# A retention layer and two feed-forward layers on one core: GpSimd's differences one form at a time, sums of x on VectorE, products of a round in groups of five and two

### What is the reference?

```python
for t in range(S):
    state = gamma[None, :, None, None] * state + np.einsum('bhd,bhe->bhde', k[:, :, t], v[:, :, t])
    y[:, :, t] = scale * np.einsum('bhd,bhde->bhe', q[:, :, t], state)
...
h = x @ w_in                                      # layer 0
g = np.maximum(h, 0.0) + np.log1p(np.exp(-np.abs(h)))
x = g @ w_out
...
h = x @ w_in                                      # layer 1
g = h * np.clip(h + 3.0, 0.0, 6.0) / 6.0
out = g @ w_out
```

### What does the change do?

- GpSimd's sums of x (`combine_x`) are gone. In layer 0 VectorE makes t1, t2 and t3 chunk by chunk in the last four retention chunks, reading c from PSUM, and t4 in one piece later; in layer 1 it makes them in four pieces beside block 0's steps.
- GpSimd's lo parts of the weights' forms are seven subtractions of 128x256 each instead of three (of two forms, one, and four).
- ScalarE's and VectorE's fourth activation unit of a round is moved behind the start of the next round, behind the copy of the first product (P1); ScalarE's hi parts of the weights' sums go right after those of the plain forms; VectorE's lo parts of w_out and the units of a round change places.
- The linear parts of the third and fourth unit of a round are written straight to `g_c`, no longer over `lin`.
- TensorE takes five products, a second matmul, two products, a second matmul; before it was three and four.

```diff
+        def linear(p, k):
+            return lin[:, k, :] if k < 2 else g_c[:, 2 * p + 3 - k, :]
...
-            def combine_x(layer):
-                if layer == 0:
-                    pool.wait_ge(x_hi_ready, CHUNKS)
-                else:
-                    pool.wait_ge(acc_free, NTB * KC)
-                    pool.wait_ge(acted, layer * UNITS)
-                b1, b2 = raw_b[:, first_k, :], raw_b[:, last_k, :]
-                c1, c2 = raw_c[:, first_k, :], raw_c[:, last_k, :]
-                t1, t2, t3, t4 = raw_t
-                pool.tensor_tensor(t1, c1, b1, ALU.subtract).then_inc(t_ready, 1)
-                pool.wait_ge(t_ready, 4 * layer + 1)
-                pool.tensor_tensor(t2, c2, t1, ALU.subtract).then_inc(t_ready, 1)
-                pool.tensor_tensor(t3, c2, c1, ALU.subtract).then_inc(t_ready, 1)
-                pool.wait_ge(t_ready, 4 * layer + 2)
-                pool.tensor_tensor(t4, t2, b2, ALU.subtract).then_inc(t_ready, 1)
-
...
-                pool.wait_ge(form_w_hi_ready, 3 * n + 1)
-                hi, lo = form_slot(p, 0, 2)
-                pool.tensor_tensor(lo, staged(job)[:, 0:2 * FORM], hi, ALU.subtract)
-                pool.wait_ge(form_w_hi_ready, 3 * n + 2)
-                hi, lo = form_slot(p, 2, 3)
-                pool.tensor_tensor(lo, a22, hi, ALU.subtract)
-                pool.wait_ge(form_w_hi_ready, 3 * n + 3)
-                hi, lo = form_slot(p, 3, 7)
-                pool.tensor_tensor(lo, sums[:, :, :].rearrange("p s n -> p (s n)"), hi, ALU.subtract
-                                   ).then_inc(form_w_ready, 1)
+
+                for i, (raw, hi_count) in enumerate(((a11, 1), (a12, 1), (a22, 2), (s1, 3), (s2, 3), (s3, 3), (s4, 3))):
+                    pool.wait_ge(form_w_hi_ready, 3 * n + hi_count)
+                    hi, lo = form_slot(p, i, i + 1)
+                    last = pool.tensor_tensor(lo, raw, hi, ALU.subtract)
+                last.then_inc(form_w_ready, 1)
...
             for layer in range(LAYERS):
-                combine_x(layer)
                 for p in range(ROUNDS):
                     combine_w(layer, p)
...
             def round_form(layer, i):
                 if i == 0:
                     act.wait_ge(*((acc_free, NTB * KC) if layer else (x_hi_ready, CHUNKS)))
-                if 2 <= i < 6:
-                    act.wait_ge(t_ready, 4 * layer + (2, 3, 4, 1)[i - 2])
+                if i == 2:
+                    act.wait_ge(t_ready, (layer + 1) * (FIRST + 1))
                 act.activation(forms[i][0][:, :, :], form_source[i], ACT.Copy).then_inc(form_x_hi_ready, 1)
...
                     last = p == ROUNDS - 1
                     copy_p1(layer, p)
+                    if p:
+                        round_step(layer, p - 1, 3)
+                    round_step(layer, p, 0)
                     if not last:
                         round_w(layer, p + 1)
-                    round_step(layer, p, 0)
+                        round_w_sums(layer, p + 1)
                     if p == 0:
                         evacuate(layer, 0)
                     if last:
                         split_out_hi(layer, 2, 0)
                     else:
-                        round_w_sums(layer, p + 1)
                         split_out_hi(layer, 1, p + 1)
-                    for k in range(1, 4):
-                        round_step(layer, p, k)
+                    round_step(layer, p, 1)
+                    round_step(layer, p, 2)
+                round_step(layer, ROUNDS - 1, 3)
                 evacuate(layer, 1)
...
+            def difference(to, a, b):
+                return dve.tensor_tensor(to, a, b, ALU.subtract)
+
+            def chunk_of_sums(g):
+
+                n = g - 2 * FIRST
+                tokens = slice(n * C, (n + 1) * C)
+                c = y(g).rearrange("p (a i) -> p a i", a=PAIRS)
+                t1, t2, t3, _ = (t[:, :, tokens] for t in raw_t)
+                dve.wait_ge(x_hi_ready, g + 1)
+                difference(t1, c[:, first_k, :], raw_b[:, first_k, tokens]).then_inc(t_link, 1)
+                dve.wait_ge(t_link, n + 1)
+                difference(t2, c[:, last_k, :], t1)
+                difference(t3, c[:, last_k, :], raw_c[:, first_k, tokens]).then_inc(t_ready, 1)
+
+            def fourth_sum(layer):
+                dve.wait_ge(t_ready, layer * (FIRST + 1) + FIRST)
+                difference(raw_t[3], raw_t[1], raw_b[:, last_k, :]).then_inc(t_ready, 1)
+
+            def sum_of_x(layer, i):
+                if i == 0:
+                    dve.wait_ge(acc_free, NTB * KC)
+                    difference(raw_t[0], raw_c[:, first_k, :], raw_b[:, first_k, :]).then_inc(t_ready, 1)
+                elif i == 1:
+                    dve.wait_ge(t_ready, layer * (FIRST + 1) + 1)
+                    difference(raw_t[1], raw_c[:, last_k, :], raw_t[0]).then_inc(t_ready, 1)
+                else:
+                    difference(raw_t[2], raw_c[:, last_k, :], raw_c[:, first_k, :]).then_inc(t_ready, 2)
...
                 dve.wait_ge(p1_ready, layer * ROUNDS + p + 1)
                 sum_products(layer, p, 1, c11(p), product(p, 1), u2(p), ALU.add, None)
                 sum_products(layer, p, 2, u2(p), product(p, 2), u2(p), ALU.add, None)
-                finish_b(layer, p, 0)
+                if p:
+                    round_finish(layer, p - 1, 3)
+                round_finish(layer, p, 0)
                 split_b(layer, p, 0)
+                sum_products(layer, p, 3, u3(p), product(p, 3), u2(p), ALU.add, 2)
+                sum_products(layer, p, 4, c21(p), u3(p), product(p, 4), ALU.subtract, 3)
                 if p == 0 and layer == 0:
                     evacuate_a()
+                sum_products(layer, p, 5, u2(p), product(p, 5), u2(p), ALU.add, None)
+                sum_products(layer, p, None, u3(p), product(p, 5), u3(p), ALU.add, None)
+                round_finish(layer, p, 1)
+                sum_products(layer, p, 6, u2(p), product(p, 6), u2(p), ALU.add, 5)
+                split_b(layer, p, 1)
                 if last:
                     split_out_lo(layer, 2, 0)
+                    split_c(layer, 0)
                 else:
                     split_out_lo(layer, 1, p + 1)
-                sum_products(layer, p, 3, u3(p), product(p, 3), u2(p), ALU.add, 2)
-                sum_products(layer, p, 4, c21(p), u3(p), product(p, 4), ALU.subtract, 3)
-                sum_products(layer, p, 5, u2(p), product(p, 5), u2(p), ALU.add, None)
-                sum_products(layer, p, None, u3(p), product(p, 5), u3(p), ALU.add, None)
-                finish_b(layer, p, 1)
-                sum_products(layer, p, 6, u2(p), product(p, 6), u2(p), ALU.add, 5)
-                split_b(layer, p, 1)
-                finish_c(layer, p, 2)
+                round_finish(layer, p, 2)
                 if last:
-                    split_c(layer, 0)
-                finish_c(layer, p, 3)
+                    round_finish(layer, p, 3)
...
                         renew_state(g)
+                    if layer == 0 and 2 * FIRST <= g < CHUNKS:
+                        chunk_of_sums(g)
                     step(layer, f + 2)
+                    if layer and 2 <= f < 5:
+                        sum_of_x(layer, f - 2)
+                    if f == NF - 2 - PRODUCTS:
+                        fourth_sum(layer)
                     if f >= NF - 2 - PRODUCTS:
                         rest_of_form(layer, f - (NF - 2 - PRODUCTS))
...
                     pe.wait_ge(x_hi_ready, g)
+                    if g > 2 * FIRST:
+                        pe.wait_ge(t_ready, g - 2 * FIRST)
...
                 for p in range(ROUNDS):
-                    for i in range(3):
+                    for i in range(5):
                         to_product(layer, p, i)
                     if p == 0:
                         to_model(layer, 0, NF - 1)
                     else:
                         to_model(layer, 1, 2 * p - 1)
-                    for i in range(3, PRODUCTS):
+                    for i in range(5, PRODUCTS):
                         to_product(layer, p, i)
                     to_model(layer, 1, 2 * p)
```

More of the change, by code:

```diff
@@ L118, in retention_ffn_kernel @@
             table = sb("table", [P, T_WIDTH], at=att)
-            sb("gap", [P, 500 + KC * TB], at=att)
+            sb("gap", [P, 5616], at=att)
             aged = sb("aged", [P, PAIRS, 2 * D], at=att)
@@ L215, in retention_ffn_kernel @@
         form_w_ready = sem("form_w_ready")
+        t_link = sem("t_link")
         t_ready = sem("t_ready")
@@ L528, in round_form, with activate @@
                     act.wait_ge(*((acc_free, NTB * KC) if layer else (x_hi_ready, CHUNKS)))
-                if 2 <= i < 6:
-                    act.wait_ge(t_ready, 4 * layer + (2, 3, 4, 1)[i - 2])
+                if i == 2:
+                    act.wait_ge(t_ready, (layer + 1) * (FIRST + 1))
                 act.activation(forms[i][0][:, :, :], form_source[i], ACT.Copy).then_inc(form_x_hi_ready, 1)
```

(26 more changed lines are left out.)

### What does the profiler show before the change?

One profiled execution on the slowest core, in us unless ns is written; L12 is line 12 of the kernel. 1 busy time (PEld: TensorE's weight loads), 2 busy tenths in 40 slices (PEclk: granted clock), 3 DMA queues, 4 the chain that ended last, 5 costly groups with the idle time before them and its releaser, 6 DMA issues.

```text
span 588.3 us, 7493 instructions
## 1 busy us (share of the span) xinstructions
PE 563.1 (96%) x2784; PEld 460.7 (78%) x2784; DVE 424.8 (72%) x598; ACT 268.7 (46%) x435; POOL 186.6 (32%) x152
## 2 busy tenths in 40 slices
PE   8999999799999889989799989999999999999997
PEld 7888888588777667768688868888788888888886
DVE  3766464778777877777766695577789998887663
ACT  1254243468576556666622423345454444434121
POOL 3804323306553445340000060003656655510000
PEclk9999999799999999999999999999999999999999
DMA  8664441222312222111232423323224222221521
GB/s 315 245 215 158 178 150 49 72 71 71 83 61 73 71 72 71 62 36 49 71 100 81 143 72 108 99 80 93 87 71 144 71 72 71 72 72 37 178 72 71
DMA packets 24899, 58.42 MB, mean 99 GB/s; under 512 B 2080, under 2 KB 2080, under 8 KB 24864
## 3 DMA queue, kind: packets, MB, share of 16 engines
q1 hardware_dynamic: 24864, 57.95, 29.8%
HBM read 54.79 MB, written 3.15 MB: 98 GB/s over the span
## 4 chain that ended last, share of the span: by engine, by line
PE 71%; DVE 14%; ACT 8%; issue 4%; DMA 1%; SPq 1%; DVEq 0%; ACTq 0%
PE psum L876 22%; PE psum L877 21%; PE psum L878 21%; DVE g_lo L707 3%; DVE sums_h L737 3%; ACT lin L541 3%; ACT lin L539 2%; ACT lin L537 2%; PE psum L870 2%; PE psum L830 2%; PE psum L859 2%; DVE g_hi L705 1%; PE psum L846 1%; DMA qk_lead<-qk_in 1%; DVE w_out L648 1%
## 5 line engine op out<-in xcount | busy, mean ns | idle before, releaser
L876 PE MATMUL psum<-g_hi,w_out 128*128 128x512 f32 x384 | 152.1, 396 | 12.0 <-DVE g_lo L707 12.0
L877 PE MATMUL psum<-g_lo,w_out 128*128 128x512 f32 x384 | 149.8, 390 | 0.0
L878 PE MATMUL psum<-g_hi,w_out 128*128 128x512 f32 x384 | 149.6, 390 | 0.0
L876 PEld LDWEIGHTS psum<-g_hi,w_out 128*128 128x128 f32 x384 | 72.2, 188 | 33.4 <-DVE g_lo L707 17.7
L876 PE MATMUL psum<-form_hi,w_in 128*128 128x512 f32 x224 | 87.4, 390 | 1.5 <-DVE form_lo L686 1.5
L877 PE MATMUL psum<-form_lo,w_in 128*128 128x512 f32 x224 | 87.2, 389 | 0.0
L878 PE MATMUL psum<-form_hi,w_in 128*128 128x512 f32 x224 | 87.1, 389 | 0.0
L878 PEld LDWEIGHTS psum<-g_hi,w_out 128*128 128x128 f32 x384 | 72.2, 188 | 15.3
L877 PEld LDWEIGHTS psum<-g_lo,w_out 128*128 128x128 f32 x384 | 72.3, 188 | 14.5
L737 DVE TENSOR_TENSOR sums_h<-psum,sums_h 128x512 f32<-128x512 f32 x96 | 63.6, 684 | 12.4 <-PE psum L878 12.4
L441 POOL TENSOR_TENSOR sums<-stage 128x256 f32<-128x256 f32 x16 | 12.4, 778 | 142.6 <-DMA stage<-weights_in 142.6
(11 more groups left out here) (88 smaller groups left out, 835.0 us busy)
## 6 DMA issues: line engine op xcount, KB each, us to landing
stage<-weights_in SPq DMA_DIRECT2D x80, 512.0 KB, 3.8
qk<-qk_in SPq DMA_DIRECT2D x16, 256.0 KB, 3.2
kv<-kv_in SPq DMA_DIRECT2D x6, 512.0 KB, 3.8
qk_lead<-qk_in SPq DMA_DIRECT2D x8, 256.0 KB, 6.6
kv_lead<-kv_in SPq DMA_DIRECT2D x4, 512.0 KB, 8.3
out_t<-raw_b SPq DMA_DIRECT2D x8, 256.0 KB, 4.8
out_t<-g_c SPq DMA_DIRECT2D x4, 256.0 KB, 2.1
table<-table_in SPq DMA_DIRECT2D x1, 518.0 KB, 6.2
```

The source lines that it names most:

```text
L876: pe.matmul(to, w[0], x[0], start=start, stop=False)
L877: pe.matmul(to, w[0], x[1], start=False, stop=False)
L878: return pe.matmul(to, w[1], x[0], start=False, stop=stop)
```

### What were the times without the change?

| what | before |
|---|---|
| time, median of 3 runs | 591.37 us (591.26 to 592.24) |
| the profiled execution: its time / its span | 590.37 us / 588.3 us |
| TensorE matmul busy | 563.1 us (96%), 2784 matmuls |
| VectorE busy | 424.8 us (72%) |
| ScalarE busy | 268.7 us (46%) |
| GpSimd busy | 186.6 us (32%) |
| mean granted TensorE clock | 0.994 |

### Did it help?

The kernel now needs 4.5% less time.

The changed kernel takes 564.79 us (median of 4 runs, 564.43 to 565.68), the kernel before 591.38 us beside it (591.26 to 592.24): a ratio of 0.955, 95% interval 0.9533 to 0.9566, or 26.6 us less. The forecast was 576 us with a range of 569 to 586, so the kernel is faster than the range holds.

What follows compares the result with a forecast made beforehand. TensorE bounds the kernel, at best one matmul each 0.225 us, so only places short of that pace can win. 5 + 2.3 + 9 - 1 = 15 us less gives 576 us, range 569 to 586.

Steps and rivals of the forecast that it cites:

- First stretch: Layer 0, 100 to 130 us, GpSimd's sums of x: 6.4 us lost; taking GpSimd out gives 5 us back.
- Second stretch: Layer 1, 340 to 355 us, the same sums of x: 2.6 us lost, 2.3 us back.
- Layer 0's rounds: Eight rounds lose about 15 us to order and to GpSimd's holds of VectorE; 9 us back.
- three reasons for the 9 us: In layer 0: shorter GpSimd holds, 5.4 us more for the second g, fourth unit's activation no longer delaying P1's copy.
- New waits in the retention chunks: Last retention chunks: about 1 us of new waits, counted against the gain.
- The way to the other side: First unit's g 2 us later in each of 16 rounds, layer 1's VectorE near full: 600 us; chance of slower 0.07.

### Why was the prediction wrong in its size?

**The main cause.** The forecast was 576 us, 15 us less; the kernel became 26.6 us faster. Most of the gain comes from the order in which ScalarE and VectorE go through a round of layer 0. With the whole old order put back in the changed kernel the time is 585.0 us in place of 564.8; with only TensorE's part of the old order back it is 564.95 us; with TensorE's new part and the two engines' old lists it is 583.05 us. Three pieces of these lists make the difference: ScalarE waited until the buffer `lin` had been read before a round's last unit, it made the hi parts of the next weights ahead of the first unit, and VectorE made w_out's lo parts ahead of two additions. A kernel with only these three changed in the two lists took 567.48 us against 583.05 us, and layer 0's rounds took 116.4 us in place of 131.0 us from first to last product. The second part is GpSimd: with its sums of x put back alone the time is 574.5 us.

**First stretch, 100 to 130 us, forecast 5 us back.** The reading was right, the size about right. Beside GpSimd's four sums VectorE's subtractions took 2.77 to 2.89 us instead of 0.69 us, and TensorE stood still for 3.5 us and then ran at a lower granted clock. The first product of layer 0 now starts 6.9 us earlier. Counted from the moment when the last input of the sums is there, it comes 6.6 us earlier; with the sums alone back on GpSimd it came 5.2 us later again.

**Second stretch, the same sums in layer 1, forecast 2.3 us.** It is 2.9 us: so much longer was the time from layer 0's last product to layer 1's first with the sums alone back on GpSimd.

**Layer 0's rounds, forecast 9 us of about 15 lost.** This is the step that failed: the term of 9 us. The rounds gave 12.4 us between their first and last product, and by subtraction another 3.5 us behind it: 15.9 us, about all that had been lost. (With the whole old order put back, the two stretches grew by 12.3 and 6.5 us, the second with a lower granted clock in it.) The prediction let some 6 us of the loss stay and gave no reason for it. It called the loss one of order, which is right, but noted only that VectorE and ScalarE were 76% and 66% busy, and did not add up what follows on what. That sum stood in the trace: one round of ScalarE's and VectorE's instructions, each waiting for the one before on its own engine or the other, took 17.23 us, and 3.3 us of it were pieces that the diff moves out. What is left, 13.9 us, is below TensorE's 14.96 us, so by that sum nothing of the loss had to stay. The loop without the three pieces was measured at 14.27 us.

**Its three reasons for the 9 us were wrong too.** The forecast gave credit to GpSimd's single forms and to the groups of five and two. The single forms alone made a ratio of 0.9993 (interval 0.9969 to 1.0017), and taking them out of the changed kernel left it at 565.05 us. In a round of the old order one hold of 2.07 us on g's lo part became one of 0.4 us there and one of 1.1 us on w_out's; in the changed kernel the single forms do relieve VectorE, 401.6 us busy against 424.8 us, but it has slack there and the time does not show it. The old grouping in the changed kernel took 564.95 us. The third reason, that the fourth unit no longer delays the copy of a round's first product, did not hold either: with that unit at its old place the rounds took the same 116.4 us. The unit stands in the loop at either place, ahead of that copy or behind it.

**New waits in the retention chunks, forecast 1 us lost.** They did not show: VectorE's twelve small sums took 0.41 to 0.42 us each, and TensorE has no idle time in these chunks, from 20 to 135 us.

**The way to the other side, 600 us.** It did not come. In layer 1 the rounds take 116.5 us before and after; VectorE's 38.57 busy us of 40 held much waiting inside instructions. They fell to 31.32 us, and with GpSimd's large pieces back in the changed kernel they were 35.95 us; TensorE started 178 or 179 matmuls in all three.

**What stays open.** Which share the wait for `lin`, the early hi parts and w_out's lo parts have in the loop. Only the last was put back by itself: 570.8 us, with a single wait of 3.0 us in the first round, a lower clock behind it, and full pace from 180 us on. The other two, and pairs of the three, were not tried; the three together are shown. Nor was it tried to leave the sums of x on GpSimd in small pieces, so how much of their gain comes from the move to VectorE and how much from the smaller pieces is open. The kernels with the whole old order and with the fourth unit at its old place reached layer 0's first product 2.8 and 3.2 us late, ahead of all that they change; why is open.

### What carries over to other kernels?

When TensorE falls short and no other engine is full, follow one period of the slow engines by their start times, instruction by instruction, and add up only what follows on what. If the loop is longer than TensorE's period, look for pieces that can leave it: here pieces of 3.3 us by the timeline brought it from about 17 to 14.3 us, below TensorE's 14.96 us, and what lay beside it, the grouping of the products and the length of GpSimd's instructions, was worth nothing. Of two ways to be rid of GpSimd's holds, one was tried on the sums of x, the move to VectorE, and its undoing cost 9.8 us (about 2 us of it ahead of the first sum); the other was tried on the lo parts of the forms, the cut into pieces, and brought nothing.

### What did the runs show of the hardware?

**Which VectorE instructions GpSimd holds.** In the kernel before, VectorE's additions with one operand in PSUM ran beside GpSimd's work in all rounds, and none was held (ns, shortest, median, longest):

```profile
L737 DVE TENSOR_TENSOR sums_h<-psum,sums_h x96: 673/684/692, 151.8 to 536.7; 128x512 f32<-128x512 f32 x96
L737 DVE TENSOR_TENSOR sums_h<-sums_h,psum x16: 687/687/689, 161.9 to 533.6; 128x512 f32<-128x512 f32 x16
```

Subtractions with both operands in SBUF took 0.69 us alone, 2.76 us beside GpSimd's difference of four forms, whose median is 2.40 us, and up to 2.89 us beside its sums of x, which took 2.40 to 2.85 us each. The Trainium skill, page "SBUF — State Buffer", section "SBUF: two separate sides", says that the two engines share a pair of ports as an exclusive lock, taken for a whole instruction, and names VectorE's instructions with two SBUF inputs among those that need it. The traces agree. The chunks' sums of x read PSUM too, and one of them shows the same: it started at 79.15 us while GpSimd worked on a product from 78.56 to 79.86 us, and took its usual 0.42 us.

**The same wait can cost twice.** The kernel before and the one with single forms alone both wait 3.5 us for w_out's lo parts near 105 us. The first then shows a granted clock of 0.86 and 0.90 and 105 matmuls in 30 us. The second:

```profile
100.00:112.00 12.00, 8.50 (x38) 6.71 (x37) 11.17 (x8) 3.94 (x6) 8.88 (x4) 1.00 0.12 36
112.00:130.00 18.00, 18.00 (x81) 14.92 (x80) 14.09 (x21) 12.88 (x20) 0.00 (x0) 1.00 0.27 94
```

That is 119 matmuls at full clock, a loss of 14.5 matmuls or 3.3 us against 6.4 us. The clock fell, from 2.4 GHz towards 1.2 for part of the window, in one execution and not in the other after the same idle time; the two are executions of different kernels. The kernel with such waits also spreads more: the kernel before ran in 588.6 to 593.7 us in 13 runs with mean granted clocks of 0.991 to 0.997, the changed one in 564.4 to 565.7 us in 4 runs, all at 1.00. That the clock makes this spread is likely and not shown. The Trainium skill, page "TensorE: Matmul & The Clock Gate", section "Part 1: The HAM clock gate", says that the same kernel measures different numbers of slow matmuls from run to run, depending on the phase of the clock gate at the kernel's start. The mean clocks of the kernel before vary from run to run too; no run here shows the phase.
